# A fused attention, token-mixing and routed-expert kernel: another order of the row chunks, mixing blocks that follow it, another pick of short jobs, and ScalarE's first exponent ahead of an eviction

## The chip, the cores and the metric

The kernel runs on one core of a Trainium2 chip. The metric is the device time of one execution in microseconds; the number given is the median of several executions.

## The reference

Three stages, all in fp32: attention in which each row keeps its 32 largest scores, a gated mixing of each token with the one before it, and a layer of 8 experts of which each token uses one.

```python
# attention: B, H, S, D = 4, 8, 576, 64
scores = scale * (q @ k.transpose(0, 1, 3, 2))
kth = np.partition(scores, -32, axis=-1)[..., -32:-31]
scores = np.where(scores >= kth, scores, -1e9)
attn = np.exp(scores - scores.max(-1, keepdims=True))
attn = attn / (attn.sum(-1, keepdims=True) + 1e-9)
x = attn @ v                         # then heads side by side: (4, 576, 512)
# mixing: x_prev is x moved by one token
xk = mu_k * x + (1 - mu_k) * x_prev
xr = mu_r * x + (1 - mu_r) * x_prev
kk = np.maximum(xk @ w_k, 0)         # 512 -> 1024
x = sigmoid(xr @ w_r) * (kk * kk @ w_v)   # 512 -> 512, 1024 -> 512
# experts: logits = x @ w_gate; expert e of token s is the argmax, or the one
# of the token before where sigmoid(x @ w_local) >= 0.5
h = np.maximum(x[b, s] @ w1[e], 0)   # 512 -> 1024
out[b, s] = softmax(logits)[e] * (h @ w2[e])
```

## The kernel before

The attention runs in 72 steps (18 for each batch). A step is a pair of heads for a chunk of 128 rows; a batch has four full chunks, 0 to 3, of four steps each, and chunk 4 with the last 64 rows, whose two steps each take four heads. In a step TensorE makes the scores, VectorE finds the 32 largest of each row by 8 MAX8 and 6 MATCH_REPLACE8, ScalarE and GpSimd make the softmax, and TensorE turns the probabilities and multiplies them with V three steps later (`LAG = 3`). Beside the steps TensorE has a queue of jobs, laid out when the kernel is built: the transposes of K and Q (`K`, `Q`, `T`), the three products of the mixing (`k`, `r`, `v`) for a block of tokens, and then the router's logits (`l`) and the transposed rows that are stored for the experts (`g`). A block can start once the attention output of all of its tokens is there; places A and B of a step each take jobs worth 2.75 modelled microseconds, two PSUM banks serve them in turn, and where the queue is short matmuls without use (L1137) are issued. Behind the last job the routing is worked out, and then the expert tiles run.

Of the kernel before, what the change touches and what calls it, by code (L numbers as in the profile page):

```python
# [12 lines left out]
B, H, S, D = 4, 8, 576, 64  # L13
# [5 lines left out]
CH = 6  # L19
# [11 lines left out]


CPB = FULL + 1
ORDER = [[0, 4, 1, 2, 3]] + [[0, 1, 2, 3, 4] for _ in range(B - 2)] + [[4, 0, 1, 2, 3]]
STEPS = [(b, c, p) for b in range(B) for c in ORDER[b] for p in range(PAIRS if c < FULL else PAIRS // 2)]
NSTEPS = len(STEPS)
SPB = NSTEPS // B
# [10 lines left out]
    return 2 * p + slot if c < FULL else 4 * p + 2 * half + slot  # L48

BLOCKS = []
for _b in range(B):
    if _b == 0:
        _cuts = [(0, 128, 0), (513, 576, 4), (128, 256, 1), (256, 384, 2), (384, 513, 3)]
    elif _b < B - 1:
        _cuts = [(0, 128, 0), (128, 256, 1), (256, 384, 2), (384, 576, 4)]
    else:
        _cuts = [(513, 576, 4), (0, 128, 0), (128, 256, 1), (256, 384, 2), (384, 513, 3)]
    BLOCKS += [(_b, _t0, _t1 - _t0, _b * CPB + _c) for _t0, _t1, _c in _cuts]  # L60
NBLK = len(BLOCKS)
NMAX = max(n for _, _, n, _ in BLOCKS)

# [14 lines left out]
def logits_of(i):  # L78

    b = BLOCKS[i][0]  # L80
    last = [max(j for j, (b_, t0, n, _) in enumerate(BLOCKS) if b_ == b and t0 < (f + 1) * RC and t0 + n > f * RC) for f in range(CH)]
    return [f for f in range(CH) if last[f] == i]


def steps_of(i, c):

    b, t0, n, _ = BLOCKS[i]
    return max(k for k, (b_, h, p) in enumerate(STEPS) if b_ == b and (p == c if h < FULL else p == c // 2)
               and 128 * h < t0 + n and t0 <= min(128 * (h + 1), S))

# [22 lines left out]
def schedule():  # L115
# [7 lines left out]
    for i, (b, t0, n, q) in enumerate(BLOCKS):  # L123
        for kind, total in (("k", FC), ("r", DC), ("v", DC)):
            todo += [(kind, i, x, 0) for x in range(packed(i, total)[1])]
        rows = [("g", b * CH + f, i, 0) for f in logits_of(i)]
        logits = [("l", i, 0, 0)] if rows else []
        todo += rows + logits if i < NBLK - 1 else logits + rows
    rank = {"K": 0, "Q": 0, "T": 0, "l": 2, "g": 2, "v": 2, "r": 2, "k": 2}
    todo.sort(key=lambda j: (rank[j[0]],))  # L130

    def available(job, k, place):

        kind, at, x, ready = job
        if kind in "KQT" and (k, place) < (loaded_at.get(at, NSTEPS), ""):
            return False
        if k < ready:
            return False
        if kind in "kr":
            before = at == 0 or all(("v", at - 1, y) in finished for y in range(packed(at - 1, DC)[1]))  # L140
            return before and all(mixed.get((at, c), k) < k for c in range(DC))
        if kind == "v":
            return all(squared.get((at, y), k) < k for y in range(packed(at, FC)[1]))
        if kind in "lg":
            i = at if kind == "l" else x
            return all(scaled.get((i, y), k) < k for y in range(packed(i, DC)[1]))
        return True
# [8 lines left out]
    while todo or started:  # L156
        for place in "AB":
            done = 0
            room = min(room, 0.0) + (ROOM if k < NSTEPS else TAIL)[place]
            ends = ENDS[place]  # L160
            while ends > 0 and room > 0 and (started or todo):
                if started is None:
                    can = [j for j in todo if available(j, k, place)]
                    job = next((j for j in can if j[0] not in "KQT" or k >= needed(j[1])), next(iter(can), None))
                    if job is None:
                        break
                    todo.remove(job)
                    started = [job, 0]
                    order.append(job[:3])
                job, part = started  # L170
                costs = parts_of(job[:3])
                room -= costs[part]
                fill.setdefault((k, place), []).append((len(order) - 1, part))
                started[1] += 1
                if started[1] == len(costs):
                    started = None
                    ends -= 1
                    finished[job[:3]] = (k, place)
                    if job[0] == "T":
                        loaded_at[job[1] + 2] = k + 2  # L180
                    where = (k, ("A1", "A2", "A3")[min(done, 2)]) if place == "A" else (k, "B") if done == 0 else (k + 1, "C")
                    done += 1
                    evict.setdefault(where, []).append(len(order) - 1)
                    drained[job[:3]] = k if place == "A" else k + 1
                    at = where[0]
                    if job[0] == "k":
                        squared[job[1], job[2]] = at
                    if job[0] == "v":
                        scaled[job[1], job[2]] = at
        free = DC  # L190
        for i, (b, t0, n, q) in enumerate(BLOCKS):
            for c in range(DC):
                if free and (i, c) not in mixed and steps_of(i, c) + LAG <= k and all(
                        finished.get((kind, i - 2, x), (k + 1, ""))[0] <= k
                        for kind, total in (("k", FC), ("r", DC)) for x in range(packed(i - 2, total)[1] if i > 1 else 0)):
                    mixed[i, c] = k
                    units.setdefault(k, []).append((i, c))
                    free -= 1
            if any((i, c) not in mixed for c in range(DC)):
                break  # L200
        k += 1
        assert k < 2 * NSTEPS
# [43 lines left out]
_at = 0  # L246
# [12 lines left out]
def build(nc, q, k, v, mu_k, mu_r, w_k, w_v, w_r, w_gate, w_local, w1, w2, consts, out):  # L259
# [8 lines left out]
    with ctx:  # L268
# [236 lines left out]
        def _(pool):  # L505
# [14 lines left out]
            def divide(n):  # L520

                wait(pool, rc_done, n + 1)
                nc.gpsimd.tensor_scalar(P[n % 3][:, 1, :], P[n % 3][:, 1, :], RD[:, n % 2, 1:2], None, ALU.mult).then_inc(scaled[1], 1)  # L523

            def difference(i, c):

                u = MIX_PLACE[i, c]
                b, t0, n, _ = BLOCKS[i]
                wait(pool, o_ready, steps_of(i, c) + 1)
                nc.gpsimd.tensor_tensor(DX[:, u % 2, 0:n], XT[:, b % 2, c, 1 + t0:1 + t0 + n], XT[:, b % 2, c, t0:t0 + n], ALU.subtract).then_inc(dx_done, 1)  # L530

            def add_mix(i, c):

                u = MIX_PLACE[i, c]
                b, t0, n, _ = BLOCKS[i]
                for w in range(2):
                    wait(pool, mt_done, 2 * u + w + 1)
                    if i > 1:
                        wait(pool, job_done, last_job("kr"[w], i - 2) + 1)
                    nc.gpsimd.tensor_tensor(XM[:, i % 2, w, c, 0:n], MT[:, u % 2, w, 0:n], XT[:, b % 2, c, t0:t0 + n], ALU.add).then_inc(mix_done, 1)  # L540

            def squares(j):

# [14 lines left out]
            def gate(j):  # L558

                _, i, _ = JOBS[j]  # L560
                _, t0, n, _ = BLOCKS[i]
                ds = slices_of(JOBS[j])
                x1 = X1T[:, ds[0]:ds[-1] + 1, t0:t0 + n]
                wait(pool, job_out, j + 1)
                wait(pool, sig_done, count_to("r", last_job("r", i)))
                nc.gpsimd.tensor_tensor(x1, x1, SG[:, ds[0]:ds[-1] + 1, 0:n], ALU.mult).then_inc(x1_done, 1)

            def products(k, place):
                for j in EVICT.get((k, place), []):
# [75 lines left out]
        def _(act):  # L645
# [61 lines left out]
            def job_evict(j):  # L707
# [8 lines left out]
                    nc.scalar.activation(KQT[b % 2][:, p, :, FULL * 128:S], bank[:, 0:2 * REST].rearrange("p (w x) -> p w x", w=2),  # L716
                                         ACT.Copy).then_inc(job_out, 1)
                elif kind in "krv":
                    _, t0, n, _ = BLOCKS[at]
                    fs = slices_of(JOBS[j])  # L720
                    got = bank[:, 0:len(fs) * n].rearrange("p (f x) -> p f x", x=n)
                    if kind == "k":
# [1 line left out]
                    elif kind == "r":  # L724
                        if at > 0:
                            wait(act, x1_done, count_to("v", last_job("v", at - 1)))
                        nc.scalar.activation(SG[:, fs[0]:fs[-1] + 1, 0:n], got, ACT.Tanh, scale=0.5).then_inc(job_out, 1)
                    else:
                        if j == PLACE_OF["v", 0, 0]:
                            act.wait_ge(init_out, 16)  # L730
                        nc.scalar.activation(X1T[:, fs[0]:fs[-1] + 1, t0:t0 + n], got, ACT.Copy).then_inc(job_out, 1)
                elif kind == "g":
                    i = count_to("g", j) - 1
                    wait(act, row_stored[i % 2], 16 * (i // 2))
# [16 lines left out]
            for k in range(NSLOTS):  # L751
# [4 lines left out]
                    scores_out(k + 1)  # L756
                if 0 <= k - LAG < NSTEPS:
                    turned_out(k - LAG)
                job_evicts(k, "A1")
                if 0 < k <= NSTEPS:  # L760
                    exponent(k - 1, 0)
                job_evicts(k, "A2")
                if 0 < k <= NSTEPS:
                    exponent(k - 1, 1)
# [240 lines left out]
        def _(pe):  # L1005
# [62 lines left out]
            def job_part(j, part):  # L1068
# [15 lines left out]
                                                       kqs[:, "KQ".index(kind), c, :, :].rearrange("p h d -> p (h d)"), ident)  # L1084
                    last.then_inc(job_done, 1)
                elif kind in "krv":
                    b, t0, n, _ = BLOCKS[at]
                    fs = slices_of(JOBS[j])
                    if part == 0:
                        if kind == "v":  # L1090
# [232 lines left out]
```

## Time and profile before

| | |
|---|---|
| median of 3 executions | 1159.68 us (1159.44 to 1162.5) |
| the profiled execution, its own time | 1164.1 us |
| its span | 1162.2 us |
| mean granted TensorE clock | 0.952 |
| PE / PEld busy | 1085.3 us (93%) / 914.8 us (79%) |
| DVE busy | 800.9 us (69%) |
| ACT / POOL busy | 606.2 us (52%) / 551.6 us (47%) |

Busy time by stretch, from the trace (us):

| stretch | PE | DVE | ACT | POOL | granted clock |
|---|---|---|---|---|---|
| 60 to 300 | 230.80 of 240 | 239.11 | 185.53 | 158.87 | 0.97 |
| 300 to 580 | 263.76 of 280 | 274.05 | 213.29 | 181.70 | 0.96 |
| 580 to 720 | 137.06 of 140 | 140.00 | 107.38 | 97.14 | 0.98 |
| 730 to 740 | 7.34 of 10 | 0.17 | 6.42 | 9.29 | 0.89 |
| 740 to 750 | 10.00 of 10 | 0.00 | 4.38 | 2.22 | 0.94 |
| 760 to 780 | 18.83 of 20 | 0.00 | 3.53 | 4.14 | 0.83 |
| 880 to 1162 | 266.19 of 282 | 56.69 | 34.23 | 44.90 | 0.99 |

PE is TensorE's matmuls, PEld its weight loads, DVE VectorE, ACT ScalarE, POOL GpSimd. The granted clock is the share of full speed that the throttle allowed TensorE. Up to about 730 us the attention steps run, and mixing jobs beside them; the rest of the mixing follows, its last product ending at 784.8 us and the routing's first VectorE instruction starting at 788.9 us. MAX8 (L848) takes 741 ns and MATCH_REPLACE8 (L857) 736 ns each. In the whole span VectorE waited 17.5 us in 3 waits for the copy of the scores by ScalarE (L664), the longest 11.7 us; one of them, 5.0 us, lies between 495 and 545 us, where the granted clock fell to 0.50 in the stretch 500 to 505 and 0.57 in 515 to 520.

### The profile page before, as it was taken

The page shows a single profiled execution, that of the slowest core. Times are in us where ns is not written, and L with a number is a line of the kernel's source. Part 1 is how long each engine was busy: PE and PEld are TensorE (multiplying, and loading weights), DVE is VectorE, ACT ScalarE, POOL GpSimd, SP SyncE. Part 2 cuts the span into 40 slices and gives each one's busy share as a digit, 9 for nine tenths or more (in the row PEclk, how much of TensorE's full clock was granted, in tenths as well). Part 3 has the DMA queues.
Part 4 walks back from the last instruction along what each step waited for, and adds up shares of the span by engine and source line. Part 5 has one row for each costly group of instructions (what it writes and reads, how often), then busy time and mean ns, then how long its engine had stood idle before and what let it go on. Part 6 is the DMA issues. An engine that isn't in the chain of part 4 may idle for free.

```text
span 1162.2 us, 23110 instructions
## 1 busy us (share of the span) xinstructions
PE 1085.3 (93%) x8518; PEld 914.8 (79%) x8519; DVE 800.9 (69%) x1697; ACT 606.2 (52%) x1177; POOL 551.6 (47%) x607
## 2 busy tenths in 40 slices
PE   5889999999999899989999999997899999999996
PEld 3778999888888788978899898894676777777774
DVE  5999999999999999979999999106222222222211
ACT  3668777778887777757787777510011111111110
POOL 1537667666765676755686676512211111111111
PEclk9889999899999899979999999987799999999998
DMA  6821000201110300000000000191141814411110
GB/s 141 258 66 24 8 1 8 55 22 35 28 29 2 76 21 15 1 7 9 15 2 1 15 1 8 33 383 55 46 174 40 310 38 180 169 46 36 35 36 4
DMA packets 81683, 70.82 MB, mean 61 GB/s; under 512 B 61935, under 2 KB 61935, under 8 KB 81586
## 3 DMA queue, kind: packets, MB, share of 16 engines
q1 hardware_dynamic: 77586, 58.26, 16.1%
q0 software_dynamic: 4000, 11.28, 2.9%
q8 instruction: 60, 0.98, 0.3%
q14 instruction: 37, 0.30, 0.1%
HBM read 60.08 MB, written 11.27 MB: 61 GB/s over the span
## 4 chain that ended last, share of the span: by engine, by line
PE 72%; DVE 11%; ACT 5%; SPq 4%; issue 4%; POOL 2%; DMA 1%; ACTq 0%; POOLq 0%; DVEq 0%
PE PM L1105 14%; PE SIX L1229 14%; PE PM L1236 11%; PE PM L1102 10%; PE SIX L1064 6%; DVE BIG L857 5%; DVE BIG L848 5%; PE SIX L1034 5%; PE SIX L1049 4%; PE PM L1137 2%; PE SIX L1236 2%; PE PM L1120 1%; SPq L437 1%; SPq L425 1%; SPq L436 1%
## 5 line engine op out<-in xcount | busy, mean ns | idle before, releaser
L848 DVE MAX8 BIG<-BIG 128x8 f32<-128x576 f32 x576 | 404.1, 741 | 17.5 <-ACT BIG L664 17.5
L857 DVE MATCH_REPLACE8 BIG<-BIG 128x576 f32<-128x576 f32 x432 | 316.1, 736 | 0.0
L1105 PE MATMUL PM<-XM,WMIX 128*128 128x128 f32 (+3 forms) x1728 | 225.5, 287 | 10.6 <-ACT XROW L735 7.7
L1105 PEld LDWEIGHTS PM<-XM,WMIX 128*128 128x128 f32 x1728 | 212.8, 195 | 16.8 <-ACT XROW L735 8.0
L983 DVE TENSOR_SCALAR WMIX<-SIX 128x512 f32<-128x512 f32 x22 | 15.2, 692 | 238.3 <-PE SIX L1229 238.3
L518 POOL TENSOR_TENSOR P<-BIG,P 128x576 f32<-128x576 f32 x96 | 133.8, 1415 | 41.3 <-ACT P L652 40.5
L1102 PE MATMUL PM<-KSQ,WMIX 128*128 128x128 f32 (+3 forms) x1152 | 149.0, 286 | 3.2 <-ACT BIG L713 3.2
L1102 PEld LDWEIGHTS PM<-KSQ,WMIX 128*128 128x128 f32 x1152 | 141.2, 194 | 7.1 <-issue 3.6
L1236 PE MATMUL PM<-BIG,WMIX 128*128 x288 | 126.6, 592 | 0.0
L625 POOL DMA_INDIRECT out<-WMIX,RT x25 | 25.0, 1001 | 201.1 <-ACT WMIX L803 142.7
L664 ACT ACTIVATE BIG<-SIX 128x1152 f32<-128x1152 f32 x72 | 81.2, 1128 | 47.5 <-PE SIX L1034 43.1
L1236 PEld LDWEIGHTS PM<-BIG,WMIX 128*128 128x128 f32 x288 | 53.3, 190 | 60.3 <-issue 60.3
L1064 PE MATMUL SIX<-BIG 128*64 128x128 f32 (+1 forms) x1600 | 100.1, 276 | 0.0
L1229 PEld LDWEIGHTS SIX<-WMIX,X1T 128*128 128x128 f32 x704 | 84.2, 197 | 15.1 <-issue 14.1
L1064 PEld LDWEIGHTS SIX<-BIG 128*64 128x64 f32 x1600 | 83.1, 144 | 9.6 <-issue 3.8
L1229 PE MATMUL SIX<-WMIX,X1T 128*128 128x128 f32 x704 | 85.1, 281 | 5.8 <-ACT WMIX L788 5.8
L1034 PE MATMUL SIX<-BIG 64*128 64x64 f32 (+1 forms) x512 | 89.4, 463 | 0.8 <-ACT BIG L716 0.8
L670 ACT ACTIVATE BIG<-SIX 128x1152 f32<-128x1152 f32 x72 | 81.2, 1128 | 8.0 <-PE SIX L1050 8.0
L523 POOL TENSOR_SCALAR P<-P,RD 128x576 f32<-128x576 f32 x48 | 82.8, 1725 | 0.0
L1229 PE MATMUL SIX<-WMIX,XM 128*128 128x128 f32 x704 | 82.2, 275 | 0.0
L1034 PEld LDWEIGHTS SIX<-BIG 64*128 64x128 f32 x512 | 59.0, 192 | 27.5 <-issue 20.3
L1229 PEld LDWEIGHTS SIX<-WMIX,XM 128*128 128x128 f32 x704 | 80.4, 192 | 0.0
(139 smaller groups left out, 1460.5 us busy)
## 6 DMA issues: line engine op xcount, KB each, us to landing
BIG<-in_moe_w SPq DMA_DIRECT2D x16, 2048.0 KB, 12.8
x_rows<-XROW SPq DMA_DIRECT2D x24, 192.0 KB, 2.1
BIG<-in_k SPq DMA_DIRECT2D x32, 128.0 KB, 2.4
BIG<-in_q SPq DMA_DIRECT2D x32, 128.0 KB, 2.5
BIG<-in_v SPq DMA_DIRECT2D x32, 128.0 KB, 2.4
WMIX<-in_moe_w_k SPq DMA_DIRECT2D x1, 2048.0 KB, 8.9
WMIX<-in_moe_w_v SPq DMA_DIRECT2D x1, 2048.0 KB, 15.5
WMIX<-in_moe_w_r SPq DMA_DIRECT2D x1, 1024.0 KB, 10.9
```

What stands on the lines that cost most here:

```text
L518: nc.gpsimd.tensor_tensor(P[n % 3][:, t, :], SC[n % 3][:, t, :], P[n % 3][:, t, :], ALU.subtract).then_inc(sub_done, 1)
L523: nc.gpsimd.tensor_scalar(P[n % 3][:, 1, :], P[n % 3][:, 1, :], RD[:, n % 2, 1:2], None, ALU.mult).then_inc(scaled[1], 1)
L664: nc.scalar.activation(SC[n % 3], SCORES, ACT.Copy, scale=float(D) ** -0.5).then_inc(s_ready, 1)
L670: nc.scalar.activation(PT[:, :, :].rearrange("p c x -> p (c x)"), PTR[:, :, :].rearrange("p b x -> p (b x)")[:, 0:9 * 128], ACT.Copy).then ...
L848: nc.vector.max(TOP[:, n % 2, t, 8 * r:8 * r + 8], src[:, t, :]).then_inc(top, 1)
L857: nc.vector.match_replace(WK[:, t, :], TOP[:, n % 2, t, 8 * r:8 * r + 8], src[:, t, :], NEG).then_inc(top, 1)
L1034: last = nc.tensor.matmul(o, qt[:, 128 * c:128 * (c + 1)], kt, start=True, stop=True)
L1064: last = nc.tensor.matmul(PO[64 * t:64 * t + 64, at], V[b % 2][:, head_of(n, t, half), x, :], PT[:, FULL * t + x if x < FULL else 2 * FULL ...
L1102: last = nc.tensor.matmul(o, wv[:, c, f * 128:(f + 1) * 128], KSQ[:, c, 0:n], start=(c == 0), stop=(c == FC - 1))
L1105: last = nc.tensor.matmul(o, (wk if kind == "k" else wr)[:, c, f * 128:(f + 1) * 128], XM[:, at % 2, "kr".index(kind), c, 0:n], start=(c = ...
L1229: last = nc.tensor.matmul(PS[:, h, f * TILE:(f + 1) * TILE], W1S[h][:, c, f * 128:(f + 1) * 128], XGT[:, c, :], start=(c == 0), stop=(c == ...
L1236: last = nc.tensor.matmul(PY[u % 3][:, :], HT[:, f, :], weight(DC * FF + f * DM, DM), start=(f == 0), stop=(f == FC - 1))
```

## The change

The chunks of a batch are taken in another order: 0, 1, 4, 2, 3 in the first batch, 0, 1, 2, 4, 3 in the two in the middle, 0, 1, 2, 3, 4 in the last. The mixing's blocks are made from that order: one block for each chunk, except that the last batch has one block for chunks 3 and 4 together. So the first batch keeps its blocks of 128, 128, 63, 128 and 129 tokens (in another order), the middle batches have 128, 128, 128, 63 and 129 where they had 128, 128, 128 and 192, and the last has 128, 128, 128 and 192 where it had 63, 128, 128, 128 and 129. A block may be made of several runs of tokens, and its mixing, gating and evictions go run by run. After a short job (K, Q, T, l, g) the queue takes a mixing product if one is ready, v products wait for the logits and rows of earlier batches, and the last block's logits come before its rows as elsewhere. ScalarE runs the first exponent of a step in front of the evictions of the first place, and GpSimd's division is written as a tensor_tensor with a broadcast operand.

```diff
--- before.py
+++ after.py
@@ -31,7 +31,9 @@
 
 
 CPB = FULL + 1
-ORDER = [[0, 4, 1, 2, 3]] + [[0, 1, 2, 3, 4] for _ in range(B - 2)] + [[4, 0, 1, 2, 3]]
+
+ORDER = [[0, 1, 4, 2, 3]] + [[0, 1, 2, 4, 3] for _ in range(B - 2)] + [[0, 1, 2, 3, 4]]
+CUTS = [[1, 1, 1, 1, 1] for _ in range(B - 1)] + [[1, 1, 1, 2]]
 STEPS = [(b, c, p) for b in range(B) for c in ORDER[b] for p in range(PAIRS if c < FULL else PAIRS // 2)]
 NSTEPS = len(STEPS)
 SPB = NSTEPS // B
@@ -48,16 +50,24 @@
     return 2 * p + slot if c < FULL else 4 * p + 2 * half + slot
 
 
+def tokens_of(order, chunks):
+
+    seen = set(order[:order.index(chunks[-1]) + 1])
+    old = set(order[:order.index(chunks[0])])
+    there = [t for t in range(S) if {t // 128, max(t - 1, 0) // 128} <= seen and not {t // 128, max(t - 1, 0) // 128} <= old]
+    first = [t for t in there if t - 1 not in there]
+    return [(t0, next(t for t in range(t0, S + 1) if t not in there) - t0) for t0 in first]
+
+
 
 BLOCKS = []
 for _b in range(B):
-    if _b == 0:
-        _cuts = [(0, 128, 0), (513, 576, 4), (128, 256, 1), (256, 384, 2), (384, 513, 3)]
-    elif _b < B - 1:
-        _cuts = [(0, 128, 0), (128, 256, 1), (256, 384, 2), (384, 576, 4)]
-    else:
-        _cuts = [(513, 576, 4), (0, 128, 0), (128, 256, 1), (256, 384, 2), (384, 513, 3)]
-    BLOCKS += [(_b, _t0, _t1 - _t0, _b * CPB + _c) for _t0, _t1, _c in _cuts]
+    _at = 0
+    for _n in CUTS[_b]:
+        _chunks = ORDER[_b][_at:_at + _n]
+        _runs = tokens_of(ORDER[_b], _chunks)
+        BLOCKS.append((_b, _runs, sum(n for _, n in _runs), _b * CPB + _chunks[-1]))
+        _at += _n
 NBLK = len(BLOCKS)
 NMAX = max(n for _, _, n, _ in BLOCKS)
 
@@ -78,15 +88,25 @@
 def logits_of(i):
 
     b = BLOCKS[i][0]
-    last = [max(j for j, (b_, t0, n, _) in enumerate(BLOCKS) if b_ == b and t0 < (f + 1) * RC and t0 + n > f * RC) for f in range(CH)]
+    last = [max(j for j, (b_, runs, _, _) in enumerate(BLOCKS) if b_ == b and any(t0 < (f + 1) * RC and t0 + n > f * RC for t0, n in runs))
+            for f in range(CH)]
     return [f for f in range(CH) if last[f] == i]
 
 
 def steps_of(i, c):
 
-    b, t0, n, _ = BLOCKS[i]
+    b, runs, _, _ = BLOCKS[i]
     return max(k for k, (b_, h, p) in enumerate(STEPS) if b_ == b and (p == c if h < FULL else p == c // 2)
-               and 128 * h < t0 + n and t0 <= min(128 * (h + 1), S))
+               and any(128 * h < t0 + n and t0 <= min(128 * (h + 1), S) for t0, n in runs))
+
+
+def runs_of(i):
+
+    runs, at = [], 0
+    for t0, n in BLOCKS[i][1]:
+        runs.append((t0, at, n))
+        at += n
+    return runs
 
 
 
@@ -125,7 +145,7 @@
             todo += [(kind, i, x, 0) for x in range(packed(i, total)[1])]
         rows = [("g", b * CH + f, i, 0) for f in logits_of(i)]
         logits = [("l", i, 0, 0)] if rows else []
-        todo += rows + logits if i < NBLK - 1 else logits + rows
+        todo += logits + rows
     rank = {"K": 0, "Q": 0, "T": 0, "l": 2, "g": 2, "v": 2, "r": 2, "k": 2}
     todo.sort(key=lambda j: (rank[j[0]],))
 
@@ -140,6 +160,9 @@
             before = at == 0 or all(("v", at - 1, y) in finished for y in range(packed(at - 1, DC)[1]))
             return before and all(mixed.get((at, c), k) < k for c in range(DC))
         if kind == "v":
+
+            if any(j[0] in "lg" and BLOCKS[j[1] if j[0] == "l" else j[2]][0] < BLOCKS[at][0] for j in todo):
+                return False
             return all(squared.get((at, y), k) < k for y in range(packed(at, FC)[1]))
         if kind in "lg":
             i = at if kind == "l" else x
@@ -161,7 +184,9 @@
             while ends > 0 and room > 0 and (started or todo):
                 if started is None:
                     can = [j for j in todo if available(j, k, place)]
-                    job = next((j for j in can if j[0] not in "KQT" or k >= needed(j[1])), next(iter(can), None))
+                    can = [j for j in can if j[0] not in "KQT" or k >= needed(j[1])] or can
+
+                    job = next((j for j in can if order[-1][0] in "krv" or j[0] in "krv"), next(iter(can), None))
                     if job is None:
                         break
                     todo.remove(job)
@@ -520,24 +545,29 @@
             def divide(n):
 
                 wait(pool, rc_done, n + 1)
-                nc.gpsimd.tensor_scalar(P[n % 3][:, 1, :], P[n % 3][:, 1, :], RD[:, n % 2, 1:2], None, ALU.mult).then_inc(scaled[1], 1)
+                nc.gpsimd.tensor_tensor(P[n % 3][:, 1:2, :], P[n % 3][:, 1:2, :],
+                                        RD[:, n % 2, 1:2].unsqueeze(2).to_broadcast([128, 1, S]), ALU.mult).then_inc(scaled[1], 1)
 
             def difference(i, c):
 
                 u = MIX_PLACE[i, c]
-                b, t0, n, _ = BLOCKS[i]
+                b = BLOCKS[i][0]
                 wait(pool, o_ready, steps_of(i, c) + 1)
-                nc.gpsimd.tensor_tensor(DX[:, u % 2, 0:n], XT[:, b % 2, c, 1 + t0:1 + t0 + n], XT[:, b % 2, c, t0:t0 + n], ALU.subtract).then_inc(dx_done, 1)
+                for t0, at, n in runs_of(i):
+                    last = nc.gpsimd.tensor_tensor(DX[:, u % 2, at:at + n], XT[:, b % 2, c, 1 + t0:1 + t0 + n], XT[:, b % 2, c, t0:t0 + n], ALU.subtract)
+                last.then_inc(dx_done, 1)
 
             def add_mix(i, c):
 
                 u = MIX_PLACE[i, c]
-                b, t0, n, _ = BLOCKS[i]
+                b = BLOCKS[i][0]
                 for w in range(2):
                     wait(pool, mt_done, 2 * u + w + 1)
                     if i > 1:
                         wait(pool, job_done, last_job("kr"[w], i - 2) + 1)
-                    nc.gpsimd.tensor_tensor(XM[:, i % 2, w, c, 0:n], MT[:, u % 2, w, 0:n], XT[:, b % 2, c, t0:t0 + n], ALU.add).then_inc(mix_done, 1)
+                    for t0, at, n in runs_of(i):
+                        last = nc.gpsimd.tensor_tensor(XM[:, i % 2, w, c, at:at + n], MT[:, u % 2, w, at:at + n], XT[:, b % 2, c, t0:t0 + n], ALU.add)
+                    last.then_inc(mix_done, 1)
 
             def squares(j):
 
@@ -558,12 +588,13 @@
             def gate(j):
 
                 _, i, _ = JOBS[j]
-                _, t0, n, _ = BLOCKS[i]
                 ds = slices_of(JOBS[j])
-                x1 = X1T[:, ds[0]:ds[-1] + 1, t0:t0 + n]
                 wait(pool, job_out, j + 1)
                 wait(pool, sig_done, count_to("r", last_job("r", i)))
-                nc.gpsimd.tensor_tensor(x1, x1, SG[:, ds[0]:ds[-1] + 1, 0:n], ALU.mult).then_inc(x1_done, 1)
+                for t0, at, n in runs_of(i):
+                    x1 = X1T[:, ds[0]:ds[-1] + 1, t0:t0 + n]
+                    last = nc.gpsimd.tensor_tensor(x1, x1, SG[:, ds[0]:ds[-1] + 1, at:at + n], ALU.mult)
+                last.then_inc(x1_done, 1)
 
             def products(k, place):
                 for j in EVICT.get((k, place), []):
@@ -716,7 +747,7 @@
                     nc.scalar.activation(KQT[b % 2][:, p, :, FULL * 128:S], bank[:, 0:2 * REST].rearrange("p (w x) -> p w x", w=2),
                                          ACT.Copy).then_inc(job_out, 1)
                 elif kind in "krv":
-                    _, t0, n, _ = BLOCKS[at]
+                    n = BLOCKS[at][2]
                     fs = slices_of(JOBS[j])
                     got = bank[:, 0:len(fs) * n].rearrange("p (f x) -> p f x", x=n)
                     if kind == "k":
@@ -728,7 +759,9 @@
                     else:
                         if j == PLACE_OF["v", 0, 0]:
                             act.wait_ge(init_out, 16)
-                        nc.scalar.activation(X1T[:, fs[0]:fs[-1] + 1, t0:t0 + n], got, ACT.Copy).then_inc(job_out, 1)
+                        for t0, first, m in runs_of(at):
+                            last = nc.scalar.activation(X1T[:, fs[0]:fs[-1] + 1, t0:t0 + m], got[:, :, first:first + m], ACT.Copy)
+                        last.then_inc(job_out, 1)
                 elif kind == "g":
                     i = count_to("g", j) - 1
                     wait(act, row_stored[i % 2], 16 * (i // 2))
@@ -756,9 +789,9 @@
                     scores_out(k + 1)
                 if 0 <= k - LAG < NSTEPS:
                     turned_out(k - LAG)
-                job_evicts(k, "A1")
                 if 0 < k <= NSTEPS:
                     exponent(k - 1, 0)
+                job_evicts(k, "A1")
                 job_evicts(k, "A2")
                 if 0 < k <= NSTEPS:
                     exponent(k - 1, 1)
@@ -1084,7 +1117,7 @@
                                                        kqs[:, "KQ".index(kind), c, :, :].rearrange("p h d -> p (h d)"), ident)
                     last.then_inc(job_done, 1)
                 elif kind in "krv":
-                    b, t0, n, _ = BLOCKS[at]
+                    n = BLOCKS[at][2]
                     fs = slices_of(JOBS[j])
                     if part == 0:
                         if kind == "v":
```

## Rows read from the trace of the kernel before

**Rows 1.** The matmuls without use, between 60 and 720 us; the slices are span/40.
```profile
L1137 PE MATMUL PM<-C x191: 274/275/582, 59.8 to 582.7; 128*128 128x128 f32 x191
...
busy tenths in 40 slices 0092000000000500000920000000000000000000
```
**Rows 2.** Groups of TensorE by shape, 0 to 770 us: matmuls of the k and r products.
```profile
L1105 PE MATMUL PM<-XM,WMIX 128*128 128x128 f32 x1152 | 142.7, 280 | 10.3 <-ACT XROW L735 7.7 <-ACT LG L739 2.7
...
L1105 PE MATMUL PM<-XM,WMIX 128*128 128x192 f32 x192 | 33.8, 329 | 0.0
...
L1105 PE MATMUL PM<-XM,WMIX 128*128 128x63 f32 x192 | 23.7, 279 | 0.0
```
**Rows 3.** The chain of waits behind the last attention step: start us, us, what.
```profile
751.71 7.36 PE PM L1102 x64
...
765.20 12.46 PE PM L1105 x96
777.66 7.16 PE PM L1102 x64
```

## The prediction

> Until about 730 us VectorE's search sets the pace (140.00 us busy of 140 between 580 and 720), and TensorE's mixing jobs fill what the steps leave. Behind it TensorE alone carries the chain: the last product of the last block but one starts at 751.71, the last block runs from 765.20 to 784.82 [rows 3], and only then can the routing start. So the change pays or costs through the mixing work that is left when the attention ends.
>
> Busy time over count gives 0.124 us for each matmul of width 128, 0.176 at 192 and 0.123 at 63 [rows 2]. A block has 160 of them: about 20 us, 28 us and 20 us. Each middle batch thus gets some 12 us more of work and the last batch 12 us less. The middle has room for most of it: TensorE issued 191 matmuls without use between 60 and 720 us, the last large cluster at about 552 to 583 us, where the fourth batch starts and nothing was ready [rows 1]; the 63-token block will be ready there. In the last batch the 128-token blocks come two steps earlier, so they should be done by about 745, where before 7.4 us of products plus 5 us of logits and rows still stood behind 751.71. Then only the 192-token block is left. I put its start at 751 (mixing behind the last step), 28 us of products, 1 us more for wider evictions and gating: 780 against 784.8, 5 us less. Earlier exponents and fewer short jobs side by side may save 1 us of the 5.0 us stall. Routing and experts only move along. Sum: 1159.7 - 6 = 1153.7 us.
>
> The strongest way to the other side: the added 24 us in the middle do not fit, TensorE falls behind VectorE or carries its surplus of about 12 us into the tail ahead of a longer last block, and the kernel takes about 1166 us.
>
> I expect 1154 us, with a range of 1146 to 1162; faster by over 0.3% 0.63, within 0.3% 0.21, slower 0.16.

## The result and the profile after

| | before | after |
|---|---|---|
| median (12 executions each) | 1160.8 us | 1157.56 us |
| lowest and highest | 1159.44 to 1165.13 | 1154.1 to 1159.97 |
| the profiled execution, its own time | 1164.1 us | 1154.28 us |
| its span | 1162.2 us | 1152.5 us |
| mean granted TensorE clock | 0.952 | 0.968 |

The ratio is 0.9971, with a 95% interval of 0.9959 to 0.9984: 0.29% faster, some 3.4 us of 1160.8. The two traces differ by 9.7 us, three times as much. The profile before is of an execution 3.3 us above its median (1164.1 against 1160.8), the one after 3.3 us below its own (1154.28 against 1157.56); so the two traces show where time can go, and the medians say how much of it counts.

The chain of waits of the changed kernel, by line at the top and then behind the last attention step (start us, us, what), answers to [rows 3]:

```profile
DVE 42%; PE 42%; issue 7%; SPq 4%; ACT 2%; POOL 2%; DMA 1%; ACTq 0%; POOLq 0%; DVEq 0%
...
745.97 17.52 PE PM L1138 x96
763.49 10.41 PE PM L1135 x64
...
779.06 0.36 DVE MX L929
```

The last block, now 192 tokens wide, starts at 745.97 (before 765.20) and takes 27.9 us (before 19.6). The routing starts at 779.06 us, before at 788.94. VectorE now has 42% of the chain; it had 11%, and TensorE 72%. These shares jump from trace to trace (a second trace of the changed kernel has 44% and 40%, one of the new order and blocks alone 8% and 73%), so nothing is built on them here. From the routing's start on, these two traces take the same time: 1162.2 - 788.9 = 373.3 us before, 1152.5 - 779.1 = 373.4 after.

The groups by shape, 0 to 770 us, answer to [rows 2]:

```profile
L1138 PE MATMUL PM<-XM,WMIX 128*128 128x128 f32 x1152 | 142.7, 278 | 4.3 <-ACT KSQ L754 3.5 <-ACT X1T L763 0.8
...
L1138 PE MATMUL PM<-XM,WMIX 128*128 128x63 f32 x288 | 35.1, 275 | 1.0 <-ACT KSQ L754 1.0
L1138 PE MATMUL PM<-XM,WMIX 128*128 128x192 f32 x96 | 17.5, 349 | 3.2 <-POOL XM L569 3.2
```

A matmul of width 128 takes 142.7 / 1152 = 0.124 us, one of 63 takes 0.122 and one of 192 takes 0.182: about the prices that the forecast had (0.124, 0.123 and 0.176). One block of 192 is left where there were two in this window, and each of the three blocks of 63 tokens costs as much as one of 128.

The first fence has the matmuls without use (now L1170) of the whole span, 268 where there were 330; between 60 and 720 us they are 131, where [rows 1] has 191. The second has VectorE's waits for ScalarE's copies and sums and answers to the 5.0 us stall of before. From 100 to 720 us this kernel's view of VectorE's waits is empty; up to 735 us only these two are left, one at the start and one behind the last search:

```profile
L1170 PE MATMUL PM<-C x268: 275/275/580, 17.2 to 693.2; 128*128 128x128 f32 x134
...
busy tenths in 40 slices 4990300000000000000000012000000000000000
```

```profile
DVE BIG L881 <- ACT BIG L695: 12.3, 1, 12.3
DVE RD L899 <- ACT DEN L720: 4.7, 1, 4.7
```

The cluster at 552 to 583 us [rows 1] is gone. And the search ends earlier: its last NB (the small VectorE instruction behind each step's search) starts at 723.7 us, where it started at 729.2. The stretch from there to the routing, called the tail below, is 55.4 us; before it was 59.7 (differences of the rounded times).

### The profile page after: what moved, and what is told of

Its sections match the earlier page's. It is cut to its first block, busy times and chain, and to the rows that moved or that the text cites. A ratio compares the mean times of both kernels' runs of the same rounds, so it can differ in the third digit from the quotient of the medians.

```text
span 1152.5 us, 23346 instructions
## 1 busy us (share of the span) xinstructions
PE 1075.1 (93%) x8616; PEld 908.4 (79%) x8617; DVE 801.7 (70%) x1697; ACT 605.6 (53%) x1187; POOL 510.1 (44%) x621
## 4 chain that ended last, share of the span: by engine, by line
DVE 42%; PE 42%; issue 7%; SPq 4%; ACT 2%; POOL 2%; DMA 1%; ACTq 0%; POOLq 0%; DVEq 0%
DVE BIG L890 20%; DVE BIG L881 20%; PE SIX L1262 14%; PE PM L1269 11%; PE PM L1138 4%; PE PM L1135 3%; PE SIX L1269 2%; PE SIX L1097 1%; PE PM L1170 1%; PE SIX L1067 1%; PE SIX L1082 1%; SPq L462 1%; SPq L461 1%; DVE NB L867 1%; PE SIX L1247 1%
## 5 line engine op out<-in xcount | busy, mean ns | idle before, releaser
L1138 PE MATMUL PM<-XM,WMIX 128*128 128x128 f32 (+3 forms) x1824 | 232.4, 282 | 12.6 <-ACT KSQ L754 7.5
L1138 PEld LDWEIGHTS PM<-XM,WMIX 128*128 128x128 f32 x1824 | 219.0, 193 | 20.5 <-ACT KSQ L754 9.9
L1067 PE MATMUL SIX<-BIG 64*128 64x64 f32 (+1 forms) x512 | 86.7, 452 | 0.9 <-ACT BIG L747 0.9
L683 ACT ACTIVATE P<-BIG,NB 128x576 f32<-128x576 f32 x96 | 68.9, 765 | 32.4 <-DVE NB L867 32.4
L836 ACT ACTIVATE WMIX<-PM,RT 128x512 f32<-128x512 f32 x18 | 12.4, 687 | 128.3 <-PE PM L1269 128.3
```

Source lines behind the costliest of these rows:

```text
L683: nc.scalar.activation(P[n % 3][:, t, :], SC[n % 3][:, t, :], ACT.Relu, bias=NB[:, n % 2, t, 1:2], scale=-HUGE).then_inc(relu_done, 1)
L1067: last = nc.tensor.matmul(o, qt[:, 128 * c:128 * (c + 1)], kt, start=True, stop=True)
L1138: last = nc.tensor.matmul(o, (wk if kind == "k" else wr)[:, c, f * 128:(f + 1) * 128], XM[:, at % 2, "kr".index(kind), c, 0:n], start=(c = ...
```

## The experiments

Each was compared with executions of the kernel before on its own chip. "Search end" is the start of the last NB, "routing" that of the first routing instruction, both in the one profiled execution of each.

| kernel | median us | ratio (95%) | search end | routing | tail |
|---|---|---|---|---|---|
| before | 1160.8 | 1 | 729.2 | 788.9 | 59.7 |
| the whole change | 1157.56 | 0.9971 (0.9959 to 0.9984) | 723.7 | 779.1 | 55.4 |
| the whole change, again | 1157.7 | 0.9973 (0.9957 to 0.9988) | 725.0 | 780.6 | 55.6 |
| without the new order and blocks | 1155.89 | 0.9975 (0.9951 to 1.0000) | 722.6 | 778.3 | 55.7 |
| exponent put back | 1156.73 | 0.9950 (0.9931 to 0.9970) | 728.5 | 781.1 | 52.6 |
| middle batches put back | 1156.94 | 0.9964 (0.9949 to 0.9979) | 724.1 | 780.6 | 56.5 |
| pick of jobs put back | 1157.11 | 0.9978 (0.9962 to 0.9993) | 727.4 | 780.1 | 52.7 |
| exponent and division alone | 1162.91 | 1.0038 (1.0016 to 1.0060) | 722.3 | 785.5 | 63.2 |
| pick of jobs alone | 1159.16 | 0.9995 (0.9982 to 1.0008) | 726.0 | 785.0 | 59.0 |
| order and blocks alone | 1155.25 | 0.9952 (0.9935 to 0.9970) | 724.2 | 779.7 | 55.5 |
| the last batch's order and blocks alone | 1151.47 | 0.9919 (0.9899 to 0.9939) | 720.6 | 776.9 | 56.3 |

### The changed kernel again

No edit. 

> The changed kernel as it is, once more. Two executions traced so far end the mixing at 784.8 us (before) and 773.9 us (after), and 5.0 us of the difference is a wait of VectorE in the trace of before. Theory T (the gain is the shorter tail of mixing behind the last attention step, about 4.5 us in those traces): this run's median is 2 to 5 us under the kernel before. Its trace shows VectorE's search ending within 1 us of 724 us and the last product of the mixing ending at about 774 us; where the execution is slower than 1154 us, the excess shows as a lower granted clock in the tail (from 724 us to the first expert tile), not in the attention. Rival R (the gain is fewer waits of VectorE during the attention steps, by the earlier exponent or the other pick of jobs): slow executions show VectorE waiting for the scores, and its search ends 3 to 6 us later.

Ratio 0.9973. The profiled execution took 1158.98 us, 4.7 more than the first one. Search end came 1.3 us later, and the routing 1.5 us later. The rest lies between the routing's start and the first gather of rows (33.0 against 30.8 us, at a granted clock of 0.59 against 0.79 from 800 to 820 us) and behind it (343.6 against 342.6). VectorE waited for nothing in the attention in either. So the executions of the changed kernel spread by small amounts all along, and the routing, with its lower clock, is the largest part: 2.2 of the 4.7 us. The mixing's tail gave 0.2.

### Without the new order and blocks

```diff
-ORDER = [[0, 1, 4, 2, 3]] + [[0, 1, 2, 4, 3] for _ in range(B - 2)] + [[0, 1, 2, 3, 4]]
-CUTS = [[1, 1, 1, 1, 1] for _ in range(B - 1)] + [[1, 1, 1, 2]]
+ORDER = [[0, 4, 1, 2, 3]] + [[0, 1, 2, 3, 4] for _ in range(B - 2)] + [[4, 0, 1, 2, 3]]
+CUTS = [[1, 1, 1, 1, 1]] + [[1, 1, 1, 2] for _ in range(B - 2)] + [[1, 1, 1, 1, 1]]
```

> The order of the chunks and the mixing's blocks as in the kernel before; the other pick of short jobs, the earlier exponent and GpSimd's new division stay. Theory T: the tail is as long as before, so the time goes back to 1160 us, within 0.1% of the kernel before (at most 1 us faster by the shorter division at the end). Rival R: the gain stays, ratio 0.997 or lower.

Theory T expected the time to go back, and it did not: 0.9975, with an interval that just reaches 1. The twelve executions fall into two groups, eight from 1152.4 to 1157.5 us and four from 1162.9 to 1163.9, and the trace is of the first. It has the same queue of jobs as the kernel with the pick of jobs alone, whose routing starts 6.6 us later. Two windows of each while the last blocks run (columns: stretch, length, then busy us of PE, PEld, DVE, ACT and POOL with counts, granted clock, DMA share, GB/s), first this kernel, then that with the pick of jobs alone:

```profile
756.00:760.00 4.00, 3.85 (x34) 3.60 (x34) 0.00 (x0) 1.03 (x2) 0.83 (x1) 1.00 1.03 418
760.00:764.00 4.00, 3.85 (x35) 3.60 (x34) 0.00 (x0) 1.42 (x3) 0.85 (x2) 1.00 1.04 409
```

```profile
756.00:760.00 4.00, 3.39 (x23) 3.42 (x24) 0.00 (x0) 0.18 (x1) 0.51 (x1) 0.68 1.03 392
760.00:764.00 4.00, 4.00 (x21) 3.98 (x20) 0.00 (x0) 0.04 (x1) 0.00 (x0) 0.50 1.03 417
```

With the clock at 1.00 the stretch from 760 to 764 us holds 35 matmuls, with it at 0.50 it holds 21. Part of the short tail of 55.7 us is that the clock did not drop in these windows. What the other executions did is not in a trace.

### The exponent put back

```diff
-                if 0 < k <= NSTEPS:
-                    exponent(k - 1, 0)
                 job_evicts(k, "A1")
+                if 0 < k <= NSTEPS:
+                    exponent(k - 1, 0)
                 job_evicts(k, "A2")
```

> The changed kernel with ScalarE's first exponent behind the evictions of the first place again, all else as changed. Theory T: the step has slack there, so the time stays that of the changed kernel, 1154 to 1160 us with a ratio near 0.997. Rival R: VectorE waits for the scores in some executions, as in the trace of before (5.0 us), and the median goes back to 1160 us or more.

The ratio is 0.9950, if anything better than with the earlier exponent (0.9971 and 0.9973; the intervals overlap). The rival is right in one thing: VectorE waits again, 2.7 us in this trace, in the waits of VectorE from 100 to 720 us (line waited for: us in total, times, longest):

```profile
DVE RD L899 <- ACT DEN L720: 2.0, 2, 1.2
DVE BIG L881 <- ACT BIG L695: 0.7, 1, 0.7
```

But the search ended 4.8 us later (728.5 against 723.7) and the routing started only 2.0 us later (781.1 against 779.1). So in this pair of traces the later end of the search did not pass on whole. The clock had a part in it: from 732 to 740 us it was 1.00 here and 0.50 with the earlier exponent.

### The middle batches put back

```diff
-ORDER = [[0, 1, 4, 2, 3]] + [[0, 1, 2, 4, 3] for _ in range(B - 2)] + [[0, 1, 2, 3, 4]]
-CUTS = [[1, 1, 1, 1, 1] for _ in range(B - 1)] + [[1, 1, 1, 2]]
+ORDER = [[0, 1, 4, 2, 3]] + [[0, 1, 2, 3, 4] for _ in range(B - 2)] + [[0, 1, 2, 3, 4]]
+CUTS = [[1, 1, 1, 1, 1]] + [[1, 1, 1, 2] for _ in range(B - 1)]
```

> The two middle batches with the order and the blocks of before (one block of 192 tokens at their end); first and last batch, pick of jobs, exponent and division as changed. About 23 us less work for TensorE in the middle, and the matmuls without use come back at the start of the last batch. Theory T: the last batch's queue is empty before its last block either way, so the tail is that of the changed kernel and the ratio is 0.997 again. If instead the middle's finer blocks carry part of the gain, by keeping TensorE from running out of work and its clock from falling, the ratio goes up to 0.999 or 1.000.

0.9964, as theory T had it: the middle's finer blocks are not needed, although the matmuls without use came back (354 records against 268) at the start of the fourth batch. The median is 0.8 us under that of the changed kernel on the same chip (1156.94 against 1157.7), with intervals that overlap.

### Exponent and division alone

This and the next two are the second round; "theory S" there is what was left of T. The edit is to the kernel before:

```diff
-                nc.gpsimd.tensor_scalar(P[n % 3][:, 1, :], P[n % 3][:, 1, :], RD[:, n % 2, 1:2], None, ALU.mult).then_inc(scaled[1], 1)
+                nc.gpsimd.tensor_tensor(P[n % 3][:, 1:2, :], P[n % 3][:, 1:2, :],
+                                        RD[:, n % 2, 1:2].unsqueeze(2).to_broadcast([128, 1, S]), ALU.mult).then_inc(scaled[1], 1)
...
-                job_evicts(k, "A1")
                 if 0 < k <= NSTEPS:
                     exponent(k - 1, 0)
+                job_evicts(k, "A1")
```

> The kernel before (its order of chunks, its blocks, its queue of jobs) with only ScalarE's first exponent ahead of the first place's evictions and GpSimd's division as a tensor_tensor. Theory S (the gain is the shorter tail, and two parts of the change each give it alone: the new blocks, which empty the queue before the last block, or the other pick of jobs, which puts rows and logits between products, so that either can be undone without loss): neither part is here, so the tail from the end of VectorE's search to the routing's first instruction is 59 us again (59.5 in the trace before, 55.3 after, 55.8 with the old blocks), and the ratio is 0.999 to 1.001. Rival R (the gain is in the attention steps, fewer waits of VectorE by the earlier exponent): ratio 0.997, VectorE's search ends at 722 to 725 us without a wait for the scores.

Neither came: the kernel is slower, 1.0038, clear of 1. Seven of its twelve executions took 1159.2 to 1163.3 us and five 1166.8 to 1172.5; the trace, of 1162.4 us, is of the first group. The search ends as early as rival R had it (722.3), and yet the routing starts at 785.5, since the tail is 63.2 us long. The chain of waits in it, and the window in which the last block starts:

```profile
747.86 7.36 PE PM L1103 x64
...
760.58 13.65 PE PM L1106 x96
774.23 7.16 PE PM L1103 x64
```

```profile
760.00:764.00 4.00, 4.00 (x20) 4.00 (x21) 0.00 (x0) 0.18 (x1) 0.00 (x0) 0.50 0.95 317
```

The search ends 6.9 us earlier than in the trace before and the routing starts only 3.4 us earlier: TensorE still has its blocks to do, part of them at half the clock. This speaks against rival R: VectorE's earlier end is worth little while the queue of TensorE is what ends last. What made the five slow executions slow is in no trace.

### The pick of jobs put back

```diff
-                    can = [j for j in can if j[0] not in "KQT" or k >= needed(j[1])] or can
-
-                    job = next((j for j in can if order[-1][0] in "krv" or j[0] in "krv"), next(iter(can), None))
+                    job = next((j for j in can if j[0] not in "KQT" or k >= needed(j[1])), next(iter(can), None))
```

> The changed kernel with the old pick of jobs (a short job may follow a short job); the new order, blocks, exponent and division stay. Theory S: the new blocks alone keep the shorter tail, about 55 us from the end of the search to the routing, and the ratio stays 0.997. If the pick of jobs carries the gain by itself, the ratio goes to 0.999 or 1.000 and the tail to 58 us or more.

0.9978, routing at 780.1: the new blocks keep the gain without it. The tail is 52.7 us, of an execution whose search ended at 727.4.

### The pick of jobs alone

The edits of "without the new order and blocks", of "the exponent put back", and the old division, all on the changed kernel. 

> The other pick of jobs alone (with the rule that holds v products back and the last block's logits ahead of its rows): order of chunks, blocks, exponent and division as before. Theory S: tail of 55 to 56 us, ratio 0.997 to 0.998. Rival R: ratio 1.000, since exponent and division are as before, and VectorE waits for the scores in some executions.

Two more rules of the queue stay as in the changed kernel, here, in the kernel above and in the next two: the v products wait for earlier batches' logits and rows, and the logits of every block come ahead of its rows. In the kernel before only the last block had its logits first, as the diff shows; so it is all the other blocks that changed.

0.9995, tail 59.0: nothing. Theory S fell in its second half, that the pick of jobs alone gives the gain too. What is common to every kernel that gained clearly is the new order and blocks of the last batch.

### Order and blocks alone

The changed kernel with exponent, division and pick of jobs as before; the two rules named above stay new. 

> The new order of chunks and the new blocks alone; pick of jobs, exponent and division as before. Five traced executions with the new blocks start the routing at 779.1 to 781.1 us, three of four with the old blocks at 785.0 to 788.9 us. Theory B (the blocks carry the gain by themselves; the other parts give nothing that can be seen): ratio 0.996 to 0.998, routing from 780 to 782 us, tail of 53 to 56 us. Rival I (it takes the blocks together with the earlier exponent or the division): ratio 0.999 to 1.001, routing later than 783 us.

0.9952, theory B. The last block starts at 746.58 us, the routing at 779.7.

### The last batch alone

As the one above, and then

```diff
-ORDER = [[0, 1, 4, 2, 3]] + [[0, 1, 2, 4, 3] for _ in range(B - 2)] + [[0, 1, 2, 3, 4]]
-CUTS = [[1, 1, 1, 1, 1] for _ in range(B - 1)] + [[1, 1, 1, 2]]
+ORDER = [[0, 4, 1, 2, 3]] + [[0, 1, 2, 3, 4] for _ in range(B - 1)]
+CUTS = [[1, 1, 1, 1, 1]] + [[1, 1, 1, 2] for _ in range(B - 1)]
```

> Only the last batch gets the new order and blocks (128, 128, 128 and 192 tokens); the first three batches, the pick of jobs, exponent and division are as before. Theory B in its narrow form (all of the gain is made in the last batch, where the blocks come two steps earlier and the queue is empty before the last one): ratio 0.996 to 0.998, tail of 53 to 56 us. If the finer blocks of the middle are needed, by what they do to the clock or to waits at the start of the last batch, the ratio is 0.999 or more.

0.9919: more than any kernel before it, and better than both forms expected. On the same chip it is 3.8 us faster than all of the new order and blocks (1151.47 against 1155.25). Its chain of waits from the last block on:

```profile
743.07 18.19 PE PM L1135 x96
761.26 10.41 PE PM L1132 x64
...
776.94 0.36 DVE MX L926
```

The last block starts 3.5 us earlier than in the kernel with all of the new blocks. VectorE waits for nothing from 100 to 720 us here; with the new order and blocks in all batches its waits in that stretch are

```profile
DVE BIG L878 <- ACT BIG L692: 1.4, 1, 1.4
DVE RD L896 <- ACT DEN L717: 0.9, 2, 0.4
```

Where the two searches part can be read from the NB instructions, one for each of the 72 steps. The 18th, at the end of the first batch, starts at 189.5 us with all of the new order and blocks and at 189.4 with the last batch's alone, and the 45th, in the middle of the third batch, at 456.2 and 455.7. The 54th, at the end of the third batch, starts at 548.7 and 544.6.

## Why the forecast had the last block right and the sum wrong

In this part "the search's end" is the start of the last NB, the small VectorE instruction behind each step's search, and "the tail" is the time from there to the routing's first VectorE instruction.

**The main cause.** The kernel is faster because of the last batch's new order and blocks, which leave TensorE less to do once the attention ends. Its chunks run 0, 1, 2, 3, 4 instead of 4, 0, 1, 2, 3, so the first three blocks of 128 tokens are ready two steps earlier, and chunks 3 and 4 share one block of 192 tokens: four blocks (three of about 20 us and one of 28) where there were five of about 20. With the new order and blocks in the last batch only, and the earlier exponent, the new division and the new pick of jobs left out, the kernel took 1151.47 us, a ratio of 0.9919 (0.9899 to 0.9939), about 9.4 us less than before. With the old order and blocks and the new pick of jobs it stayed at 0.9995 (0.9982 to 1.0008). Before, TensorE had two whole blocks to do around and behind the search's end at 729.2 us: one from 728.6 to 759.1, between the last attention steps, and one from 765.2 to 784.8. With the whole change the last product of the block ahead is issued at 724.8 us, the queue is empty, and TensorE waits 3.2 us for the mixing before it starts the last block at 746.0, and at 743.1 with the last batch's part alone.

**How much of it the traces place in the last batch.** The last NB of the third batch is the 54th of 72. These rows end with its start, in us, in the kernel before and in the one with the last batch's part alone:

```profile
L834 DVE TENSOR_TENSOR NB<-BIG,C x54: 130/142/897, 22.2 to 551.9; 128x4 f32<-128x4 f32 x54
```

```profile
L864 DVE TENSOR_TENSOR NB<-BIG,C x54: 132/141/940, 22.1 to 544.6; 128x4 f32<-128x4 f32 x54
```

From there to the routing's start the kernel before takes 237.1 us and the other 232.4: 4.7 us less, 3.4 of it in the tail (56.3 us against 59.7). The other 7.3 us between the two traces arose before the last batch, where order and blocks are the same. Of these, 5.9 us are waits of VectorE that only the trace before has. That trace is a slow one, 3.6 us above the median on the chip of the comparison (1164.1 against 1160.48), so some 4 to 5 us of the 9.4 remain that the last batch's steps and tail don't account for. One candidate was never run by itself: the kernel with the last batch's part alone also has the changed kernel's rules that every block's logits come ahead of its rows and that v products wait for earlier batches' logits and rows, and the first of these reorders jobs in the first three batches too. Together with the new pick of jobs and the old blocks the two rules gave nothing (the 0.9995 above); without that pick they are untested.

**Where the rest went.** The whole change gained only 0.29%, 3.4 us, so its other parts give back some 6 us. By the ratios, the new order in the first three batches with the finer blocks of the two middle ones costs 3.8 us (0.9952 against 0.9919; 1155.25 against 1151.47 us on the same chip), and the earlier exponent, the new division and the new pick of jobs on top cost 2.2 (0.9971 against 0.9952). The intervals of the first pair, 0.9935 to 0.9970 and 0.9899 to 0.9939, only just overlap; those of the second pair overlap for the most part, and the two were measured on different chips. So the forecast's sum of 5 us for the last batch, nothing for the others and 1 us for the small parts stands against 9.4, -3.8 and -2.2.

**Start and length of the last block: right.** The forecast said that the last block would start at 751 us, take 28 us of products and end near 780. The trace has 745.97, 27.9 and 773.9. The start was 5 us early because the search ended at 723.7 us and not at 729.2: the trace before held a 5.0 us wait for the scores, and it was of an execution of 1164.1 us against a median of 1160.8, so the wait is probably not in most of them. The forecast took 5 us for this part. From the third batch's last NB to the routing the two traces of the whole change have 5.2 and 4.8 us less than the trace before, so for that one trace the size was right as well; the three other traced kernels with the old last batch spread from 232.1 to 240.2 us in this stretch, with the clock of TensorE in the tail, so its size in the median is not pinned down. One gap was misread: between the end of the products at 759.07 and the last block's start at 765.20 lie 6.1 us, not 5.

**"The middle has room for most of it": this step failed.** The forecast counted the matmuls without use (191 records between 60 and 720 us) as room for two times 12 us more of blocks, and put the cost at nothing. Many of them did disappear (no cluster at 552 to 583 us any more), so the work went where it was expected to go, and it was not free: with the first batch's new order it cost the 3.8 us above. The traces place that cost in the third batch. At the end of the first batch the search stands at 189.5 us with the new blocks everywhere and 189.4 with the last batch's alone, and in the middle of the third at 456.2 and 455.7. At the third's end it stands at

```profile
L864 DVE TENSOR_TENSOR NB<-BIG,C x54: 131/143/1005, 21.9 to 548.7; 128x4 f32<-128x4 f32 x54
```

against 544.6: half a batch took 92.5 us instead of 88.9. There, 1.8 us are waits of VectorE for ScalarE, which evicts, squares and gates the added jobs together with GpSimd; what the rest is stays open. The lead then lost carries through, with a search's end at 724.2 against 720.6 us, a last block at 746.6 against 743.1 and a routing at 779.7 against 776.9. In the whole change the price is smaller: with only the middle batches put back it took 1156.94 us (0.9964, 0.9949 to 0.9979), 0.8 us less than the whole change on the same chip, which the intervals don't tell apart. So the middle's part of the 3.8 us hangs on one trace of each kernel, and the first batch's new order was never run by itself.

**"Earlier exponents and fewer short jobs may save 1 us": not borne out.** The forecast took 1 us for them. On top of the new order and blocks, they and the new division came out 2.2 us worse, within the noise. Exponent and division alone on the kernel before took 1162.91 us, 1.0038 (1.0016 to 1.0060), some 4.4 us more, and this is clear of noise; but it comes largely from five of twelve executions at 1166.8 to 1172.5 us, of which there is no trace. Taken out of the whole change, the earlier exponent left 0.9950 (0.9931 to 0.9970) against 0.9971, with intervals that overlap. It does what it should for VectorE: in the whole change's two traces there is no wait for ScalarE between 100 and 720 us, and there are 2.7 us with the exponent put back. Why it doesn't pay is open. The evictions that it stands in front of free the PSUM banks of TensorE's jobs, which would be one way; the new division is another, as exponent and division were never tried apart on the kernel before. The traces hold a hint on the division: behind the routing's start, the four kernels with the old division take 372.8 to 373.6 us, and of seven traces with the new one six take 375.0 to 376.6 (the seventh 373.4; on one and the same chip 373.3 stands against 375.1 and 375.6), although the division's last use lies before the routing. The pick of jobs alone changed nothing (0.9995).

**What stays open.** With the old order and blocks but all other parts new, the kernel took 1155.89 us, 0.9975 (0.9951 to 1.0000), although exponent and division alone lose and the pick of jobs alone gives nothing. Eight of its twelve executions lay between 1152.4 and 1157.5 us, four near 1163.5. Its trace, one of the eight, shows a granted clock of 1.00 through the last block, where the kernel with the same queue and the old exponent and division had 0.50 from 760 to 764 us. Whether pick, exponent and division together keep the clock up, or the profiled execution was a lucky one, isn't settled. So the parts don't simply add, and the 3.8 and 2.2 us above hold for the order in which they were taken apart.

**The clock in the tail.** The granted clock of the whole change in the stretch behind the search (PE, PEld, DVE, ACT, POOL busy with counts, then the clock, DMA share, GB/s):

```profile
724.00:728.00 4.00, 2.36 (x30) 1.92 (x28) 0.01 (x1) 4.00 (x7) 3.06 (x3) 1.00 0.00 0
728.00:732.00 4.00, 2.38 (x13) 2.41 (x14) 0.17 (x1) 1.76 (x6) 3.18 (x3) 0.72 0.00 0
732.00:736.00 4.00, 4.00 (x38) 3.62 (x39) 0.00 (x0) 1.98 (x4) 0.00 (x0) 0.50 0.01 4
736.00:740.00 4.00, 4.00 (x39) 3.74 (x35) 0.00 (x0) 2.30 (x7) 2.14 (x5) 0.50 0.18 51
740.00:744.00 4.00, 1.58 (x42) 1.25 (x40) 0.00 (x0) 1.90 (x4) 1.73 (x4) 1.00 0.26 55
```

TensorE was busy 2.4 us of 4 from 724 to 728 and again from 728 to 732 us, and then its clock was at 0.50, the 1.2 GHz level, until 740: 40 matmuls of the product with V took 2.40 us there and 1.39 at full clock a moment later. The Trainium skill (TensorE: Matmul & The Clock Gate, Part 1) says that the throttled state is the default and that activity of TensorE lifts it; the trace agrees, with the clock at 0.50 behind the two partly idle stretches and at 1.00 again behind the two busy ones. With the exponent put back the same 40 matmuls took 1.39 us both times, though TensorE was busy only 2.6 and 2.1 us of 4 in the two stretches from 728 to 736, and the tail was 52.6 us instead of 55.4; how much of that is the clock can't be read from two traces.

## What to carry to other kernels

When a queue of side work runs beside a saturated engine, cut it so that the queue is empty when that engine ends, and try it first on the stretch whose end sets the kernel's: here the kernel with the last batch's new order and blocks was 9.4 us faster, and with the same idea spread over all batches and three helpers 3.4. Don't count idle slots as free room: the finer blocks that filled them, with the first batch's new order, cost 3.8 us. Run the parts of a bundled change one by one, since this one's sum hid a part worth almost three times as much and parts that cost. And look at what a part brings along: the last batch's part came with two rules of the queue that reorder jobs elsewhere, and so not all of its 9.4 us can be put down to it.

## What was not expected of the hardware

GpSimd's multiplication of a 128x576 fp32 tile by a value for each partition took 1.72 us as a tensor_scalar with the value as a pointer operand and 1.15 us as a tensor_tensor with the value broadcast along the free dimension (by source line: duration ns min/median/max, first and last start; first the kernel before, then after):

```profile
L523 POOL TENSOR_SCALAR P<-P,RD x48: 1717/1724/1737, 35.7 to 734.9; 128x576 f32<-128x576 f32 x48
```

```profile
L548 POOL TENSOR_TENSOR P<-P,RD x48: 1136/1147/1161, 36.2 to 728.9; 128x576 f32<-128x576 f32 x48
```

It is also shorter than the 1.415 us (the median of 96) of the tensor_tensor of two full tiles of that size. GpSimd's busy time fell from 551.6 to 510.1 us, and no run here shows that the kernel's time followed. Nor was the new division run without the earlier exponent on the kernel before.
